# Loading q and k into all 128 partitions at once, and a reordered first head pair, in a bucketed attention, soft MoE and tanh feed-forward kernel

## Chip, cores and metric

The kernel runs on one core of one Trainium2 chip. The metric is the device time of one execution in microseconds (us). A profile of one execution stands beside the timed runs. Lower is better.

## What is computed

Three stages follow each other. The first is the one that the change touches: attention with 2 x 8 heads, 768 tokens and head size 64, in which a query sees only the keys of its own bucket. A bucket is the sign pattern of six projections.

```python
q_bits = (np.einsum('bhsd,dk->bhsk', q, proj) > 0).astype(np.int64)
k_bits = (np.einsum('bhsd,dk->bhsk', k, proj) > 0).astype(np.int64)
q_bucket = np.sum(q_bits * powers, axis=-1)
k_bucket = np.sum(k_bits * powers, axis=-1)
mask = q_bucket[:, :, :, None] == k_bucket[:, :, None, :]
scores = scale * np.matmul(q, k.transpose(0, 1, 3, 2))
scores = np.where(mask, scores, -1000000000.0)
scores = scores - np.max(scores, axis=-1, keepdims=True)
attn = np.exp(scores)
attn = attn / (np.sum(attn, axis=-1, keepdims=True) + 1e-09)
return np.matmul(attn, v).astype(np.float32)
```

Its output is fed to a soft mixture of experts (1536 tokens, 8 experts of 4 slots, weights `w1` and `w2`) and then to a feed-forward layer, `h = x @ w_in`, `(h - tanh(h)) @ w_out`. Everything is float32.

## The kernel before

**Tiling.** The 16 heads are worked in 8 pairs. A unit is one 128-token query tile of one head: 12 units in a pair, 96 in all, and the heads of the pair take turns. For a unit TensorE (PE) computes scores of 128 x 768 (`scores`, L946 and L947), VectorE (DVE) takes the row maximum (`row_max`, L716 and L719), ScalarE (ACT) the exponential (`exp_unit`, L498), PE transposes the result (`turn_probs`, L957), ACT and DVE copy it (L509, L728), and PE multiplies with v (`weigh`, L972). The float32 products are made of rounded high parts and remainders: each of q and k stands in `raw` twice, in partitions 0 to 63 and again in 64 to 127, because the tile `qk` keeps the high part in one half and the low part in the other. ACT writes high parts from all 128 partitions of `raw` (`high_k` L468, `high_q` L474). The low parts overwrite the lower half (`low_k`, `low_q`: on DVE, L664 and L670, and for one head on GpSimd, L434, in the first pair; on GpSimd after it). A copy of the high part of q goes from the upper to the lower half by a DMA (`copy_qa` L304).

**Bucket bits.** PE projects q and k of one head (`take_bits`, L929), DVE turns signs into bits (`stage_bits`, L679) and scales the key half (`scale_bits`, L746), and four DMAs of 48 KB put them as mask rows into partitions 64 to 95 of `qk` (`first_key_masks` L310 from SP's queue, `first_query_masks` L521 from ACT's). `scores` of the first tile of a head waits for `q_lo`, `k_lo`, `qa_copied` and `masks_in` of that head.

**The order at the start** is written out by hand on each engine. SP issues: k and q of head 0 into the lower half, `proj`, k and q of head 1 in both halves (L300, six loads of 192 KB), then `copy_qa(0)`, `first_key_masks(0)`, `load_v(0)` (L275), `phi` (L322), `copy_qa(1)`, `first_key_masks(1)`, `load_v(1)`, and the next pair's raw loads, two for each operand and head (L271). ACT issues k and q of head 0 into the upper half (L516), then `consts` (L526), and then works `high_k`, `high_q` and the query masks, head by head. DVE works `stage_bits(0, 0)`, `scale_bits(0)`, `low_k(0)`, `low_q(0)`, `stage_bits(0, 1)`, `scale_bits(1)`, `low_q(1)`. PE fills its start with products that nobody reads (`warm_up(n)`, L1008, n calls of two recorded matmuls each): 8, `take_bits(0, 0)`, 6, `take_bits(0, 1)`, 9, `scores(0)`, 9, and then the main loop, whose first act is `scores(1)`.

**After the attention**, SP's weight loads (`load_half`, L347) wait for progress of PE: for the scores of the last unit, for the last `weigh`, and later for the layers of the experts. The feed-forward layer waits for the last of them, and for `w_in` (L350).

Of the kernel before, what the change touches and what calls it, by code (L numbers as in the profile page):

```python
# [13 lines left out]
F32 = mybir.dt.float32  # L14
# [44 lines left out]
def bucket_attention_soft_moe_tanh_ffn(nc, q, k, v, proj, phi, w1, w2, w_in, w_out, consts, out):  # L59
# [114 lines left out]
    with ctx:  # L174
# [93 lines left out]
        def _(sp):  # L268
            def load_raw(side, h, pair):
                for r0 in (0, D):  # L270
                    sp.dma_start(raw[r0:r0 + D, side, h], (q, k)[side][pair, :, h, :]).then_inc(  # L271
                        (q_loaded, k_loaded)[side][h], 16)

# [3 lines left out]
            def place_masks(pair):  # L277

                par = pair % 2
                for h in range(2):  # L280
                    sp.wait_ge(q_hi[h], pair + 1)
                    sp.dma_start(qk[0:D, par, QA, h].bitcast(F32), qk[D:P, par, QB, h].bitcast(F32)).then_inc(
                        qa_copied[h], 16)
                    sp.wait_ge(bits_scaled, 2 * pair + h + 1)
                    for g in range(4):
                        kind, a = (KA, QA)[g // 2], g % 2
                        sp.dma_start(qk[D:D + 32, par, kind, h, a * HALF:(a + 1) * HALF].bitcast(F32),
                                     bits[32 * g:32 * g + 32, :].bitcast(F32)).then_inc(masks_in[h], 16)

# [8 lines left out]

            def first_raw(side, h, r0):
                sp.dma_start(raw[r0:r0 + D, side, h], (q, k)[side][0, :, h, :]).then_inc((q_loaded, k_loaded)[side][h], 16)  # L300

            def copy_qa(h):
# [3 lines left out]
            def first_key_masks(h):  # L306

                sp.wait_ge(bits_scaled, h + 1)
                for a in range(2):
                    sp.dma_start(qk[D:D + 32, 0, KA, h, a * HALF:(a + 1) * HALF].bitcast(F32),  # L310
                                 bits_of(0, h)[32 * a:32 * a + 32, :].bitcast(F32)).then_inc(masks_in[h], 16)

            first_raw(1, 0, 0)
            first_raw(0, 0, 0)
            sp.dma_start(proj32[:, :], proj).then_inc(c_proj, 16)
            for side in (1, 0):
                for r0 in (0, D):
                    first_raw(side, 1, r0)
            copy_qa(0)
            first_key_masks(0)  # L320
            load_v(0)
            sp.dma_start(phi8[:, :, :, :], phi).then_inc(c_phi, 16)  # L322
            copy_qa(1)
# [139 lines left out]
        def _(act):  # L463
            def high_k(pair, h):
                act.wait_ge(k_loaded[h], 32 * (pair + 1))
                if pair >= 2:
                    act.wait_ge(s_ready, UNITS * (pair - 1))
                act.activation(qk[:, pair % 2, KB, h], raw[:, 1, h], ACT.Copy).then_inc(k_hi[h], 1)  # L468

            def high_q(pair, h):  # L470
                act.wait_ge(q_loaded[h], 32 * (pair + 1))
# [42 lines left out]

            def first_raw(side):
                act.dma_start(raw[D:P, side, 0], (q, k)[side][0, :, 0, :]).then_inc((q_loaded, k_loaded)[side][0], 16)  # L516

            def first_query_masks(h):
                act.wait_ge(bits_staged, h + 1)
                for a in range(2):  # L520
                    act.dma_start(qk[D:D + 32, 0, QA, h, a * HALF:(a + 1) * HALF].bitcast(F32),  # L521
                                  bits_of(0, h)[D + 32 * a:D + 32 * a + 32, :].bitcast(F32)).then_inc(masks_in[h], 16)

            first_raw(1)
            first_raw(0)
            act.dma_start(const[:, :], consts).then_inc(c_const, 16)  # L526
# [122 lines left out]
        def _(dve):  # L649
# [267 lines left out]
        def _(pe):  # L917
            def take_bits(pair, h):

                r = 2 * pair + h  # L920
                pe.wait_ge(q_loaded[h], 32 * (pair + 1))
                pe.wait_ge(k_loaded[h], 32 * (pair + 1))
                if r:
# [324 lines left out]
```

## Time and profile before

| What | us |
|---|---|
| Median of 3 timed runs | 474.02 |
| Lowest, highest | 473.49, 475.07 |
| The profiled execution's own time | 475.77 |
| Its span in the profile | 474.0 |

| Engine | busy us | share of the span |
|---|---|---|
| PE (matmul) | 456.8 | 96% |
| PE weight loads | 365.6 | 77% |
| DVE | 349.0 | 74% |
| ACT | 349.2 | 74% |
| GpSimd (POOL) | 165.2 | 35% |

All times within the execution are counted from the start of its span. A busy PE says only that a matmul is in flight, and at the start many are fillers. So the chain of work that ended last and the order in time say more than the shares do. SPq and ACTq are the instructions by which SP and ACT issue DMAs.

### The profile page before, as it was taken

Reading aid. Unit: us, or ns where it says so; the run is one execution under the profiler, and the core shown is the slowest. Engines: PE = TensorE matmul, PEld = TensorE weight load, DVE = VectorE, ACT = ScalarE, POOL = GpSimd, SP = SyncE. Lnnn points to the kernel's source line nnn. Section 1 sums busy time; section 2 is a strip of 40 time slices with the busy share of each in tenths; the row PEclk is TensorE's granted clock in tenths of the full one; section 3 lists DMA queues with packets and bytes.
Section 4 is the critical chain, followed back from the end, with each engine's and each line's share of the span. In section 5 each row is a group of like instructions: output and inputs, shape, how many; then the busy total and the mean of one; then the engine's idle time right before and its main releaser. Section 6 shows DMA issues by size and latency. Waiting matters only on the chain.

```text
span 474.0 us, 9908 instructions
## 1 busy us (share of the span) xinstructions
PE 456.8 (96%) x3573; PEld 365.6 (77%) x3573; DVE 349.0 (74%) x775; ACT 349.2 (74%) x669; POOL 165.2 (35%) x225
## 2 busy tenths in 40 slices
PE   6999999999999999999998999889999999999996
PEld 4879889888898888888997424466687888888885
DVE  2587786776867768677674427449999999999992
ACT  3398797887978878788773118058899999999961
POOL 1053351543515434255000010005565474447430
PEclk8899999999999999999999999999999999999999
DMA  8816728457284581822917999980000200020002
GB/s 182 251 35 151 250 46 247 135 139 256 46 248 138 129 266 44 229 70 67 370 45 273 384 388 387 386 314 0 1 1 0 83 8 2 0 88 2 1 1 89
DMA packets 33841, 68.18 MB, mean 144 GB/s; under 512 B 3328, under 2 KB 5504, under 8 KB 33792
## 3 DMA queue, kind: packets, MB, share of 16 engines
q1 hardware_dynamic: 33296, 66.80, 44.5%
q10 hardware_dynamic: 496, 0.74, 0.7%
q8 instruction: 29, 0.48, 0.4%
q14 instruction: 20, 0.16, 0.1%
HBM read 58.09 MB, written 3.15 MB: 129 GB/s over the span
## 4 chain that ended last, share of the span: by engine, by line
PE 89%; DMA 4%; DVE 4%; ACT 1%; issue 1%; SPq 1%; DVEq 0%; ACTq 0%
PE b L972 15%; PE b L957 13%; PE b L1146 9%; PE b L946 9%; PE b L1147 9%; PE b L1148 9%; PE b L947 7%; DMA ring_b<-in_w 3%; PE b L1070 3%; PE b L929 3%; PE b L986 2%; PE b L1133 2%; PE b L1110 2%; DMA raw<-in_q 1%; PE b L1008 1%; PE b L988 1%
## 5 line engine op out<-in xcount | busy, mean ns | idle before, releaser
L716 DVE TENSOR_REDUCE st<-b 128x1 f32<-128x768 f32 x96 | 91.5, 953 | 60.7 <-PE b L947 60.7
L455 POOL TENSOR_TENSOR uu<-uu,sq 128x256 f32<-128x256 f32 x94 | 76.1, 832 | 107.4 <-ACT uu L574 107.4
L498 ACT ACTIVATE probs<-b,st 128x768 f32<-128x768 f32 x96 | 95.0, 989 | 17.3 <-DVE st L719 14.2
L509 ACT ACTIVATE pt<-b 128x512 f32<-128x512 f32 x96 | 56.9, 592 | 35.0 <-PE b L957 35.0
L957 PE MATMUL b<-const,probs 128*128 128x128 f32 x576 | 78.6, 273 | 0.5 <-ACT pt L509 0.5
L1146 PE MATMUL b<-woh,gh 128*128 128x512 f32 x192 | 75.4, 393 | 1.0 <-DVE gl_b L846 0.7
L946 PE MATMUL b<-qk 96*128 96x384 f32 x192 | 74.0, 386 | 1.0 <-ACT probs L498 1.0
L1147 PE MATMUL b<-wol,gh 128*128 128x512 f32 x192 | 74.8, 390 | 0.0
L957 PEld LDWEIGHTS b<-const,probs 128*128 128x128 f32 x576 | 66.7, 141 | 5.9 <-issue 0.9
L947 PE MATMUL b<-qk 128*128 128x384 f32 x192 | 65.3, 340 | 0.0
L415 POOL TENSOR_TENSOR qk<-raw,qk 64x256 fp32r<-64x256 f32 x42 | 29.5, 727 | 96.9 <-ACT qk L468 96.9
L1148 PE MATMUL b<-woh,gl_b 128*128 128x512 f32 x128 | 49.8, 389 | 0.0
L1146 PEld LDWEIGHTS b<-woh,gh 128*128 128x128 f32 x192 | 36.1, 188 | 11.6 <-issue 4.0
L946 PEld LDWEIGHTS b<-qk 96*128 96x128 f32 x192 | 36.5, 190 | 9.2 <-issue 7.9
L868 DVE COPY_PREDICATED gg<-mk,th 128x512 f32<-128x512 int32 x48 | 42.9, 893 | 0.0
L728 DVE COPY pt<-b 128x256 f32<-128x256 f32 x96 | 40.4, 421 | 2.1 <-PE b L957 2.1
L1147 PEld LDWEIGHTS b<-wol,gh 128*128 128x128 f32 x192 | 36.0, 188 | 7.2
L408 POOL TENSOR_TENSOR qk<-raw,qk 64x256 fp32r<-64x256 f32 x42 | 29.4, 723 | 25.9 <-ACT raw L479 25.9
L972 PE MATMUL b<-pt,vn_odd 128*64 128x128 f32 x576 | 36.7, 277 | 0.5 <-ACT pt L509 0.5
L972 PEld LDWEIGHTS b<-pt,vn_even 128*64 128x64 f32 x576 | 30.9, 137 | 7.7 <-issue 5.8
L972 PE MATMUL b<-pt,vn_even 128*64 128x128 f32 x576 | 36.7, 277 | 0.0
L972 PEld LDWEIGHTS b<-pt,vn_odd 128*64 128x64 f32 x576 | 31.0, 137 | 7.3 <-issue 4.7
(129 smaller groups left out, 801.7 us busy)
## 6 DMA issues: line engine op xcount, KB each, us to landing
ring<-in_w SPq DMA_DIRECT2D x16, 1024.0 KB, 8.9
ring_b<-in_w SPq DMA_DIRECT2D x13, 1024.0 KB, 11.5
raw<-in_k SPq DMA_DIRECT2D x31, 192.0 KB, 3.9
raw<-in_q SPq DMA_DIRECT2D x31, 192.0 KB, 4.2
wo_raw<-in_w_out SPq DMA_DIRECT2D x1, 4096.0 KB, 15.0
win<-in_w_in SPq DMA_DIRECT2D x4, 1024.0 KB, 14.2
qk<-qk SPq DMA_DIRECT2D x16, 192.0 KB, 2.6
ring_x<-in_w SPq DMA_DIRECT2D x3, 1024.0 KB, 9.5
```

The costliest lines, as they stand in the source:

```text
L455: ins = pool.tensor_tensor(uu[:, r, cols], uu[:, r, cols], sq[:, r, cols], ALU.mult)
L498: act.activation(probs[:, h].rearrange("p (a n) -> p a n", a=2), score[h][:, :].rearrange("p (a n) -> p a n", a=2)[:, :, 0:HALF], ACT.Exp, ...
L509: act.activation(pt[:, n % 2, h, 0:PT_A], ptp[:, 0:PT_A], ACT.Copy).then_inc(pt_a, 1)
L716: dve.tensor_reduce(neg, score[h][:, :].rearrange("p (a n) -> p a n", a=2)[:, :, 0:HALF], AX.XY, ALU.max, negate=True).then_inc(max_done, 1)
L868: dve.copy_predicated(gg[:, r], mk[:, r].bitcast(I32), th[:, r]).then_inc(cp_done, 1)
L946: pe.matmul(dst, qk[0:96, par, QA, h, t * P:(t + 1) * P], qk[0:96, par, KA, h, cols], start=True, stop=False)
L947: ins = pe.matmul(dst, qk[:, par, QB, h, t * P:(t + 1) * P], qk[:, par, KB, h, cols], start=False, stop=True)
L957: ins = pe.transpose(ptp[:, t * P:(t + 1) * P], probs[:, h, t * P:(t + 1) * P], ident[:, :])
L972: ins = pe.matmul(ox[64 * h:64 * h + 64, 0:P], vn[par][:, h, kt, :], pt[:, n % 2, h, kt * P:(kt + 1) * P], start=(kt == 0), stop=(kt == TI ...
L1146: pe.matmul(ob[s], gh[:, J % NG, tok], woh[:, j, :], start=(j == 0), stop=False)
L1147: pe.matmul(ob[s], gh[:, J % NG, tok], wol[:, j, :], start=False, stop=False)
L1148: ins = pe.matmul(ob[s], gl[J % NG][:, tok], woh[:, j, :], start=False, stop=(j == FT - 1))
```

## The change

The host lays q and k out with their 64 rows twice, so that one DMA fills the 128 partitions of `raw[:, side, h]`: 384 KB in one transfer in place of two of 192 KB. The semaphores `q_loaded` and `k_loaded` count 16 for each load instead of 32. For the first pair ACT no longer loads upper halves; it issues `proj`, then `consts`. SP issues k and q of head 0, then of head 1, then `copy_qa(0)`, `first_key_masks(0)`, `copy_qa(1)`, `first_key_masks(1)`, and only then `load_v(0)`, `load_v(1)`, `phi` and the next pair's loads. DVE stages and scales head 1's bits ahead of `low_q(0)`. PE's filler calls go from 6, 9, 9 to 5, 4, 4. Two helpers only name the mask addresses.

```diff
         def _(sp):
             def load_raw(side, h, pair):
-                for r0 in (0, D):
-                    sp.dma_start(raw[r0:r0 + D, side, h], (q, k)[side][pair, :, h, :]).then_inc(
-                        (q_loaded, k_loaded)[side][h], 16)
+                sp.dma_start(raw[:, side, h], (q, k)[side][pair, :, h, :]).then_inc((q_loaded, k_loaded)[side][h], 16)
...
-            first_raw(1, 0, 0)
-            first_raw(0, 0, 0)
-            sp.dma_start(proj32[:, :], proj).then_inc(c_proj, 16)
-            for side in (1, 0):
-                for r0 in (0, D):
-                    first_raw(side, 1, r0)
+            for h in range(2):
+                for side in (1, 0):
+                    load_raw(side, h, 0)
             copy_qa(0)
             first_key_masks(0)
-            load_v(0)
-            sp.dma_start(phi8[:, :, :, :], phi).then_inc(c_phi, 16)
             copy_qa(1)
             first_key_masks(1)
...
+            load_v(0)
             load_v(1)
+            sp.dma_start(phi8[:, :, :, :], phi).then_inc(c_phi, 16)
             next_raw(1)
...
-            first_raw(1)
-            first_raw(0)
+            act.dma_start(proj32[:, :], proj).then_inc(c_proj, 16)
             act.dma_start(const[:, :], consts).then_inc(c_const, 16)
...
             stage_bits(0, 0)
             scale_bits(0)
             low_k(0)
-            low_q(0)
             stage_bits(0, 1)
             scale_bits(1)
+            low_q(0)
             low_q(1)
...
             warm_up(8)
             pe.wait_ge(c_proj, 16)
             take_bits(0, 0)
-            warm_up(6)
+            warm_up(5)
             take_bits(0, 1)
-            warm_up(9)
+            warm_up(4)
             scores(0)
-            warm_up(9)
+            warm_up(4)
             pe.wait_ge(c_const, 16)
...
     def turned(a):
-        return np.ascontiguousarray(a.reshape(PAIRS, 2, S, D).transpose(0, 3, 1, 2))
+        t = a.reshape(PAIRS, 2, S, D).transpose(0, 3, 1, 2)
+        return np.ascontiguousarray(np.concatenate((t, t), axis=1))
```

## Rows read from the trace of the kernel before

**Rows 1.** The page: PE's busy time, and the shares of the chain by engine.
```profile
PE 456.8 (96%) x3573; PEld 365.6 (77%) x3573; DVE 349.0 (74%) x775; ACT 349.2 (74%) x669; POOL 165.2 (35%) x225
PE 89%; DMA 4%; DVE 4%; ACT 1%; issue 1%; SPq 1%; DVEq 0%; ACTq 0%
```

**Rows 2.** By stretch: busy us (instructions) of each engine, granted clock, DMA share, GB/s.
```profile
0.00:20.00 20.00, 15.92 (x93) 13.40 (x94) 6.34 (x13) 5.63 (x7) 2.21 (x6) 0.83 0.83 215
20.00:60.00 40.00, 38.99 (x380) 33.43 (x378) 30.09 (x79) 33.09 (x65) 14.85 (x21) 1.00 0.54 151
100.00:140.00 40.00, 39.97 (x405) 34.90 (x404) 29.17 (x77) 32.14 (x65) 14.69 (x23) 1.00 0.63 175
260.00:270.00 10.00, 9.34 (x82) 5.56 (x83) 4.47 (x11) 1.56 (x3) 0.00 (x0) 1.00 1.05 387
```

**Rows 3.** The chain, in order of time: start us, us, what.
```profile
4.56 6.07 DMA raw<-in_q
10.68 1.50 PE b L929 x8
12.19 3.79 PE b L1008 x18
16.69 2.01 PE b L1008 x18
294.17 14.59 DMA ring_b<-in_w
```

**Rows 4.** SP's own waits, 200 to 330 us: us in total, times, longest.
```profile
SPq L347 <- PE b L947: 19.7, 1, 19.7
```

**Rows 5.** By stretch at the start and half microseconds, columns as in rows 2.
```profile
2.00:3.00 1.00, 1.00 (x7) 1.00 (x6) 0.00 (x0) 0.09 (x1) 0.00 (x0) 1.00 0.80 224
5.00:6.00 1.00, 0.00 (x0) 0.00 (x0) 0.00 (x0) 0.78 (x1) 0.00 (x0) 1.00 1.06 226
9.00:10.00 1.00, 0.66 (x4) 0.36 (x2) 1.00 (x3) 0.02 (x1) 0.00 (x0) 0.50 1.03 232
13.00:14.00 1.00, 1.00 (x7) 1.00 (x7) 1.00 (x2) 0.00 (x0) 0.00 (x0) 0.50 1.06 406
15.50:16.00 0.50, 0.50 (x6) 0.50 (x6) 0.00 (x0) 0.00 (x0) 0.00 (x0) 1.00 1.08 117
```

**Rows 6.** DMA issues of 0 to 40 us: issues, KB each, median us to landing.
```profile
qk<-qk SPq DMA_DIRECT2D x4, 192.0 KB, 3.2
qk<-bits SPq DMA_DIRECT2D x10, 48.0 KB, 2.0
vn_even<-in_v SPq DMA_DIRECT2D x1, 384.0 KB, 3.3
...
const<-in_consts ACTq DMA_DIRECT2D x1, 145.0 KB, 5.8
...
qk<-bits_h SPq DMA_DIRECT2D x2, 48.0 KB, 2.6
```

**Rows 7.** Order in time, 0 to 25 us: start us, us, engine, line, operation.
```profile
0.99 3.78 PE L1008 MATMUL b<-x 128*128 128x128 f32 x16 [0.99 <-POOL x L432]
6.54 0.84 ACT L474 ACTIVATE qk<-raw 128x768 fp32r<-128x768 f32 x1 [0.76 <-DMA raw<-in_q]
6.85 0.85 PE L929 MATMUL b<-raw,proj 64*32 64x384 f32 x8 [2.07 <-DMA proj<-in_proj]
8.05 0.62 DVE L679 TENSOR_SCALAR bits<-b,const 128x384 fp32r<-128x384 f32 x1 [7.13 <-DMA const<-in_consts]
8.70 1.24 ACTq L521 DMA_DIRECT2D qk<-bits  x2
9.08 1.22 SPq L310 DMA_DIRECT2D qk<-bits  x2
9.85 0.94 DVE L670 SCALAR_TENSOR_TENSOR qk<-raw,qk 64x768 fp32r<-64x768 f32 x1
12.90 0.35 DVE L746 TENSOR_SCALAR bits_h<-bits_h 64x384 fp32r<-64x384 f32 x1
15.73 0.42 PE L946 MATMUL b<-qk 96*128 96x384 f32 x1
18.45 0.42 PE L946 MATMUL b<-qk 96*128 96x384 f32 x1
21.75 0.44 PE L946 MATMUL b<-qk 96*128 96x384 f32 x1 [0.99 <-ACT probs L498]
24.79 0.53 PE L929 MATMUL b<-raw,proj 64*32 64x384 f32 x4
```

**Rows 8.** Landing of the copy of q's high part, issues at 11.6 us.
```profile
DMA to landing us min/median/max: 3.8/3.8/3.8
```

More of the change, by code:

```diff
@@ L254, in bits_of, with mask_rows, mask_source @@
             return bits_h1 if (pair, h) == (0, 1) else bits
+        def mask_rows(par, kind, h, a):
+            return qk[D:D + 32, par, kind, h, a * HALF:(a + 1) * HALF].bitcast(F32)
+        def mask_source(pair, h, side, a):
+            first = D * side + 32 * a
+            return bits_of(pair, h)[first:first + 32, :].bitcast(F32)
         joined_before = [0]
@@ L284, in place_masks @@
                     sp.wait_ge(bits_scaled, 2 * pair + h + 1)
[L285 to L288, printed above, removed]
+                    for side, kind in ((0, KA), (1, QA)):
+                        for a in range(2):
+                            sp.dma_start(mask_rows(par, kind, h, a), mask_source(pair, h, side, a)).then_inc(
+                                masks_in[h], 16)
             def next_raw(pair):
@@ L297, in next_raw @@
                     load_raw(0, h, pair)
-            def first_raw(side, h, r0):
-                sp.dma_start(raw[r0:r0 + D, side, h], (q, k)[side][0, :, h, :]).then_inc((q_loaded, k_loaded)[side][h], 16)
             def copy_qa(h):
@@ L309, in first_key_masks @@
                 for a in range(2):
-                    sp.dma_start(qk[D:D + 32, 0, KA, h, a * HALF:(a + 1) * HALF].bitcast(F32),
-                                 bits_of(0, h)[32 * a:32 * a + 32, :].bitcast(F32)).then_inc(masks_in[h], 16)
-            first_raw(1, 0, 0)
-            first_raw(0, 0, 0)
-            sp.dma_start(proj32[:, :], proj).then_inc(c_proj, 16)
-            for side in (1, 0):
-                for r0 in (0, D):
-                    first_raw(side, 1, r0)
+                    sp.dma_start(mask_rows(0, KA, h, a), mask_source(0, h, 0, a)).then_inc(masks_in[h], 16)
+            for h in range(2):
+                for side in (1, 0):
+                    load_raw(side, h, 0)
             copy_qa(0)
             first_key_masks(0)
-            load_v(0)
-            sp.dma_start(phi8[:, :, :, :], phi).then_inc(c_phi, 16)
             copy_qa(1)
@@ L464, in high_k @@
             def high_k(pair, h):
-                act.wait_ge(k_loaded[h], 32 * (pair + 1))
+                act.wait_ge(k_loaded[h], 16 * (pair + 1))
                 if pair >= 2:
@@ L470, in high_q @@
             def high_q(pair, h):
-                act.wait_ge(q_loaded[h], 32 * (pair + 1))
+                act.wait_ge(q_loaded[h], 16 * (pair + 1))
                 if pair >= 2:
@@ L513, in copy_ot @@
                 act.activation(xt[:, n % LT], ox[:, 0:P], ACT.Copy).then_inc(ot_copied, 1)
-            def first_raw(side):
-                act.dma_start(raw[D:P, side, 0], (q, k)[side][0, :, 0, :]).then_inc((q_loaded, k_loaded)[side][0], 16)
             def first_query_masks(h):
@@ L520, in first_query_masks @@
                 for a in range(2):
-                    act.dma_start(qk[D:D + 32, 0, QA, h, a * HALF:(a + 1) * HALF].bitcast(F32),
-                                  bits_of(0, h)[D + 32 * a:D + 32 * a + 32, :].bitcast(F32)).then_inc(masks_in[h], 16)
-            first_raw(1)
-            first_raw(0)
+                    act.dma_start(mask_rows(0, QA, h, a), mask_source(0, h, 1, a)).then_inc(masks_in[h], 16)
+            act.dma_start(proj32[:, :], proj).then_inc(c_proj, 16)
             act.dma_start(const[:, :], consts).then_inc(c_const, 16)
@@ L920, in take_bits @@
                 r = 2 * pair + h
-                pe.wait_ge(q_loaded[h], 32 * (pair + 1))
-                pe.wait_ge(k_loaded[h], 32 * (pair + 1))
+                pe.wait_ge(q_loaded[h], 16 * (pair + 1))
+                pe.wait_ge(k_loaded[h], 16 * (pair + 1))
                 if r:
```

## The prediction

> **What bounds the kernel now.** I read the page first. PE is busy for 96% of the span and carries 89% of the chain, DMA 4% [rows 1]. Next I read busy time by stretch. From 100 to 140 us PE is busy 39.97 of 40 us at full clock, and from 20 to 60 us 38.99 [rows 2]: once the attention runs nothing but PE's own work counts, and no load of q or k is waited for. The first 20 us are another stage, with PE at 15.92 us and a mean granted clock of 0.83 [rows 2]. The chain there shows what bounds it: the last load of q and k lands 6.07 us after its issue, at 10.64 us. Then come 1.50 us of `take_bits`, 3.79 us of filler, `scores(0)`, 2.01 us of filler, and the main loop [rows 3]. Its first score matmul starts at 18.45 us [rows 7]. The one other place where DMA is on the chain is a weight load of 14.59 us after 294 us [rows 3], with the DMA engines saturated at 387 GB/s [rows 2]. SP starts that stream when the last scores are done, after a wait of 19.7 us [rows 4]. It starts earlier by as much as the attention does, its bytes stay the same, and so a gain at the start reaches the end of the kernel whole. The whole effect is read from one number: when does `scores(1)` start, 18.45 us before.
>
> **The loads.** In the first 10 us the core moves 224 to 232 GB/s while the DMA engines are busy throughout (share 1.03 to 1.06) [rows 5]. These transfers write 64 partitions each. When v is loaded, into 128 partitions, the same engines at the same share move 406 GB/s [rows 5], and the weight stream holds 387 [rows 2]. Bytes do not change: four operands of 384 KB, 145 KB of constants, 8 KB of proj [rows 6], together 1.73 MB. Traffic starts just after 2.0 us [rows 5]; I take 2.1. v takes 3.3 us from issue to landing [rows 6]: about 1.4 to its first byte by that same start, 1.0 for 393 kB at 406 GB/s, and the rest for other traffic and the completion, of which I give 0.6 to the completion. For 387 GB/s the last load (q of head 1) lands at 2.1 + 4.5 + 0.6 = 7.2 us, against 10.64. The q of head 0 has 0.94 MB up to its end: 2.1 + 2.4 + 0.6 = 5.1 us, against 6.5 [rows 7]. The same sum at 235 GB/s for the old layout, with some 0.3 MB of copies and masks in between, gives 2.1 + 8.6 = 10.7, which is what the trace has. Bounds for the new rate are 232 and 406: the last load lands at 10.2 or 7.0 us. I take 387 because it is the rate of an unbroken stream into 128 partitions.
>
> The Trainium skill, "SBUF — State Buffer", section "Door 1: The DMA port swizzle", says that partitions 0 to 63 reach only half of the DMA ports, and that two transfers to the two halves run one after the other. The 232 GB/s of the trace lies near its 218 for half the ports. "DMA: Bandwidth & Descriptors", section "Where 436 GB/s comes from", speaks for a smaller gain: loads from HBM are bound near 358 GB/s. By that the last load would land 0.4 us later; the measured 387 decides.
>
> SP issues four loads in place of six and proj, some 0.6 us each, and ends near 3.3 us; this lies under the transfers. The constants had to queue behind ACT's two loads and landed 5.8 us after their issue [rows 6]; DVE's first staging waited for them, to 8.05 us [rows 7]. Now they are second on ACT's queue. With traffic shared between two queues they land near 5 us (estimate: 1.4 plus v's 3.3), before the bits need them.
>
> **The path to `scores(1)`.** Head 0: q lands at 5.1. ACT's `high_q(0)` takes 0.84 and PE's `take_bits` 0.85, both to 5.95; staging 0.62 plus a handover gives 6.65 [rows 7]. ACT then issues two query masks, 1.24 us, to 7.9 and does `high_k(1)` and `high_q(1)`, 2 x 0.84, to 9.6 [rows 7]. SP, having issued `copy_qa(0)` and the two key masks (1.22), waits for that: `copy_qa(1)` 9.6 to 10.1, the key masks to 11.3, the last issued at 10.7. It lands 2.6 us later, at 13.3 [rows 6]; the copy at 9.6 + 3.8 = 13.4 [rows 8]. Bounds for these: 2.0 to 2.6 for a mask, 3.2 to 3.8 for the copy [rows 6, 8], which with the loads at 406 gives 12.6 for the earliest. The other branch ends before: loads at 7.2, `take_bits(0, 1)` 1.50 at half clock [rows 3], staging 0.62 and scaling 0.35 [rows 7], 9.7 in all; DVE's `low_q(0)` and `low_q(1)`, 0.94 each [rows 7], end at about 11.6. So `scores(1)` may start at 13.4.
>
> **`scores(0)`** needs `low_q(0)`, which the change puts behind the staging of head 1. Queued behind that staging's wait for PE are both `low_q` on DVE, and `scores(0)` waits for the first. It ends at 9.7 + 0.94 = 10.6, where head 0's masks (issued 7.6, landed 10.2 to 10.4) would allow about the same. `scores(0)` starts near 10.6 instead of 15.73 [rows 7] and is done by 12.0 even at half clock. This reorder costs nothing on the path: `scores(1)` comes later anyway, and the exponential of unit 0 is not awaited by it.
>
> **The fillers.** 11 calls fewer, 22 recorded matmuls of some 0.11 us at full clock (2.01 us for 18) or 0.21 at half (3.79 for 18) [rows 3]. The four calls ahead of `scores(0)` end at 8.7 + 1.7 = 10.4 even at half clock and so hold nothing; the old nine would have ended at 12.5 and held it. The last four end at 12.0 + 1.7 = 13.7 at half clock, 12.4 at full. So PE is ready at 13.4 or 13.7.
>
> **What moves behind.** `load_v(0)`, `load_v(1)`, `phi` are issued from 11.4 to 13.1, the next pair's four loads to 15.6. v and phi are 1.05 MB, k and q of head 0 another 0.79: at 387 GB/s from 12.8 all have landed by 18.2. The first readers are ACT and `take_bits(1, 0)`, 24.79 before [rows 7], 19.8 then; `weigh(0)` comes after it. The cover is 1.6 us; if it were gone, PE would wait for the difference. In later pairs four issues replace eight and nothing waits for them: zero. They could cost or save little either way, as PE is idle for 0.03 of 40 us [rows 2].
>
> **The clock.** Granted clock falls from full to 0.50 (1.2 GHz) after 8.5 us, after PE had sat idle for 2.07 us ahead of `take_bits` [rows 7]; it is 0.50 from 9 to past 14 us and full (2.4 GHz) again in the stretch from 15.5 [rows 5], after filler work without a gap from 12.19 [rows 3]. In the changed kernel PE has two smaller gaps (9.7 to 10.6, and up to 1 us before 13.4) where before it had unbroken filler. If the clock is full, the path ends at 13.4: 18.4 - 13.4 = 5.0 us gained, 469.0. If it is at half when the main loop starts, `scores(1)` starts at 13.7 and itself takes 0.7 more, and the row maximum and exponential behind it come later by that; the wait of 0.99 us before 21.75 [rows 7] covers the other half-rate work. Gain 4.0, 470.0. I take 4.3 us, between the two and nearer to the second, since before the clock stayed low with gaps of this kind. The bounds are 3.0 (half clock for 6 us: 0.3 + 0.7 + 2 x 0.5) and 5.8 (start at 12.6).
>
> The sum against the profiled execution is 475.77 - 4.3 = 471.5; its own time lies 1.75 above the median. Against the median it is 474.02 - 4.3 = 469.7.
>
> **Rivals.**
> 1. *The loads are no faster*: what holds 232 GB/s is the start of all traffic or the HBM source, not the number of partitions. For it: the 387 and 406 come from other arrays. Against it: engine share is already full at 232. Head 1 lands at about 10.0, `take_bits` ends 11.5, bits are staged and scaled 12.5, masks issued to 13.7 and landed 15.7; fillers end near 16.2. Gain 2.2, 471.8. Chance 0.10.
> 2. *Half clock through the ramp*. The gaps keep the clock at 0.50 for some 10 us after `scores(1)`. The first 4 us cost 0.7, each further one 0.5, 3.7 in all, and 0.3 for the later start: gain 1.0, 473.0. For it: 0.50 stood for over 5 us before with PE busy 0.66 in a sample microsecond [rows 5]. Against it: it came back under continuous work, and the ramp is nearly that. Chance 0.08.
> 3. *Slower*: the same mechanism lasting longer. At 12 us of half clock the gain of 5.0 is gone (0.3 + 0.7 + 8 x 0.5), and from there it decides; at 17 us it is 2.5 worse than nothing, 476.5. Place: the first units of pair 0, with fillers too few and too scattered to bring the clock back. Against it: full clock everywhere from 20 us on [rows 2]. Chance 0.04.
>
> The Trainium skill, "TensorE: Matmul & The Clock Gate", section "Part 1: The HAM clock gate", says that TensorE starts at half clock, is given the full one by sustained work and falls back after idling. By that rule the removed fillers are what brings rivals 2 and 3 about; the trace agrees as to the fall, which came after 2.07 us of idle.
>
> **How the numbers follow.** Forecast case (fast loads, either clock at the first scores) 0.76, its own span 468.4 to 471.0; rivals 0.10, 0.08, 0.04; something else that hides the gain 0.02. The range from 468.4 to 472.0 holds the forecast case but for 0.06 and rival 1 but for 0.03, some 0.8. A measurement of this kernel can tell about 0.3%, 1.4 us. Faster by more than that, below 472.6: the forecast case, nearly all of rival 1, and a little of rival 2, 0.88. Within it: the rest of rival 2 and the 0.02, 0.08. Slower: 0.04.
>
> **What would show it.** DMA near 390 GB/s from 3 to 6 us; the last q load of head 1 landed near 7.2; `take_bits(0, 1)` at 7 to 8; `scores(0)` near 10.6, `scores(1)` near 13.5; the same distance from there to 24.79's counterpart; the last weight stream and the end earlier by the same 4 to 5 us. Wrong if `take_bits(1, 0)` waits for raw, if the loads stay at 230 GB/s, if the granted clock in the first units is 0.5 for long, or if the main attention is shorter or longer than before.

## The result and the profile after

The changed kernel takes 472.98 us (median of 15 runs, 472.31 to 473.71) against 475.07 for the kernel before (15 runs, 473.39 to 476.25). The ratio is 0.9959, interval 0.9946 to 0.9972: 2.1 us faster, about half of the 4.3 us forecast, and 1.0 us above the forecast range of 468.4 to 472.0. The spans of the two profiled executions differ by 2.5 us (474.0 and 471.5). One execution of a later experiment (e10, 747.99 us) was disturbed and is left out of its range below.

The page of the changed kernel, busy times and chain by engine, has the same picture as [rows 1]:

```profile
PE 454.9 (96%) x3551; PEld 364.0 (77%) x3551; DVE 349.6 (74%) x775; ACT 349.2 (74%) x669; POOL 165.0 (35%) x225
PE 88%; DMA 4%; DVE 4%; ACT 1%; issue 1%; SPq 0%; DVEq 0%; ACTq 0%
```

By stretch (columns as in [rows 2, 5]), the loads and then the clock:

```profile
3.00:4.00 1.00, 1.00 (x7) 1.00 (x6) 0.00 (x0) 0.27 (x1) 0.00 (x0) 1.00 0.97 362
4.00:5.00 1.00, 0.78 (x4) 0.48 (x3) 0.00 (x0) 0.83 (x1) 0.00 (x0) 1.00 1.09 390
7.00:8.00 1.00, 0.44 (x4) 0.25 (x3) 1.00 (x2) 0.00 (x0) 0.00 (x0) 1.00 0.73 166
...
11.00:12.00 1.00, 0.00 (x0) 0.00 (x0) 1.00 (x3) 0.00 (x0) 0.00 (x0) 0.76 0.93 194
14.00:15.00 1.00, 1.00 (x7) 1.00 (x7) 0.92 (x2) 0.01 (x1) 0.00 (x0) 0.50 0.90 338
18.00:19.00 1.00, 0.86 (x6) 0.62 (x4) 0.96 (x2) 1.00 (x3) 0.00 (x0) 0.83 1.01 345
```

Loads into 128 partitions move 362 to 390 GB/s. The pairs of half loads moved 226 to 232 in the rows shown before [rows 5], and 218 to 277 in the other microseconds from 3 to 10 us of that profile. The second three rows show the granted clock falling during 11 to 12 us and coming back during 18 to 19.

The order in time, which answers to [rows 7]. In the changed kernel L940 and L941 are `scores`, L923 `take_bits`, L1002 the fillers, L740 `scale_bits`, L664 `low_q`, L433 GpSimd's `low_k(1)`.

```profile
5.21 0.84 ACT L473 ACTIVATE qk<-raw 128x768 fp32r<-128x768 f32 x1 [0.20 <-DMA raw<-in_q]
8.60 0.85 PE L923 MATMUL b<-raw,proj 64*32 64x384 f32 x8 [1.16 <-DMA raw<-in_q]
9.10 1.80 POOL L433 TENSOR_TENSOR qk<-raw,qk 64x768 fp32r<-64x768 f32 x1 [8.16 <-ACT qk L467]
10.17 0.95 DVE L740 TENSOR_SCALAR bits_h<-bits_h 64x384 fp32r<-64x384 f32 x1
11.04 1.81 DVE L664 SCALAR_TENSOR_TENSOR qk<-raw,qk 64x768 fp32r<-64x768 f32 x2
...
12.04 0.69 PE L940 MATMUL b<-qk 96*128 96x384 f32 x1 [1.50 <-DVE qk L664]
13.49 1.91 PE L1002 MATMUL b<-x 128*128 128x128 f32 x8
15.05 0.67 PE L940 MATMUL b<-qk 96*128 96x384 f32 x1
22.05 0.85 PE L923 MATMUL b<-raw,proj 64*32 64x384 f32 x8
```

Three marks tell the story: `scores(0)` starts at 12.04 (15.73 before), `scores(1)` at 15.05 (18.45), `take_bits(1, 0)` at 22.05 (24.79). So 3.40 us are won up to `scores(1)`, 0.66 are lost between it and `take_bits(1, 0)`, and 2.74 remain. From that mark to the end the profiled executions take 449.2 us before and 449.4 after: the rest of the kernel is as good as unchanged. One weight load is on the chain again, 14.31 us long against 14.59 [rows 3]:

```profile
291.94 14.31 DMA ring_b<-in_w
```

### The profile page after: what moved, and what is told of

Read it like the earlier page. It is cut to its first block, busy times and chain, and to the rows that moved or that the text cites. A ratio compares the mean times of both kernels' runs of the same rounds, so it can differ in the third digit from the quotient of the medians.

```text
span 471.5 us, 9832 instructions
## 1 busy us (share of the span) xinstructions
PE 454.9 (96%) x3551; PEld 364.0 (77%) x3551; DVE 349.6 (74%) x775; ACT 349.2 (74%) x669; POOL 165.0 (35%) x225
## 4 chain that ended last, share of the span: by engine, by line
PE 88%; DMA 4%; DVE 4%; ACT 1%; issue 1%; SPq 0%; DVEq 0%; ACTq 0%
PE b L966 15%; PE b L951 13%; PE b L940 9%; PE b L1140 9%; PE b L1142 9%; PE b L1141 9%; PE b L941 7%; DMA ring_b<-in_w 3%; PE b L1064 3%; PE b L923 3%; PE b L980 2%; PE b L1127 2%; PE b L1104 2%; DMA raw<-in_q 1%; PE b L982 1%; PE b L1021 1%
## 5 line engine op out<-in xcount | busy, mean ns | idle before, releaser
L940 PE MATMUL b<-qk 96*128 96x384 f32 x192 | 75.3, 392 | 1.7 <-DVE qk L664 1.5
L941 PE MATMUL b<-qk 128*128 128x384 f32 x192 | 66.4, 346 | 0.0
L940 PEld LDWEIGHTS b<-qk 96*128 96x128 f32 x192 | 37.3, 194 | 10.1 <-issue 7.9
L1140 PEld LDWEIGHTS b<-woh,gh 128*128 128x128 f32 x192 | 36.0, 188 | 11.6 <-issue 4.0
L941 PEld LDWEIGHTS b<-qk 128*128 128x128 f32 x192 | 37.4, 195 | 0.0
```

Of the source, the lines that this page charges most:

```text
L940: pe.matmul(dst, qk[0:96, par, QA, h, t * P:(t + 1) * P], qk[0:96, par, KA, h, cols], start=True, stop=False)
L941: ins = pe.matmul(dst, qk[:, par, QB, h, t * P:(t + 1) * P], qk[:, par, KB, h, cols], start=False, stop=True)
L1140: pe.matmul(ob[s], gh[:, J % NG, tok], woh[:, j, :], start=(j == 0), stop=False)
```

## The experiments

Line numbers shift by a few with each edit; the tiles and shapes in a row tell the operation (`b<-x` are fillers, `b<-raw,proj` is `take_bits`, `b<-qk` is `scores`). "The clock is up" or "down" stands for 2.4 or 1.2 GHz.

Each group of runs shared one chip and its runs of the kernel before. The columns "s0", "s1" and "tb" are the starts of `scores(0)`, `scores(1)` and `take_bits(1, 0)` in the one profile of each kernel; times spread over runs, and a profile is one draw from them. "Span" is that profile's.

| Kernel | median us (lowest to highest) | ratio, interval | s0 | s1 | tb | span |
|---|---|---|---|---|---|---|
| before | 475.07 (473.39 to 476.25) | 1 | 15.73 | 18.45 | 24.79 | 474.0 |
| changed | 472.98 (472.31 to 473.71) | 0.9959, 0.9946 to 0.9972 | 12.04 | 15.05 | 22.05 | 471.5 |
| e1 loads only | 474.23 (472.17 to 475.83) | 0.9955, 0.9930 to 0.9979 | 15.64 | 18.41 | 24.74 | 473.7 |
| e2 fillers only | 474.01 (473.50 to 474.48) | 0.9950, 0.9938 to 0.9962 | 14.03 | 17.02 | 23.48 | 472.7 |
| e3 old place of `low_q(0)` | 472.11 (471.43 to 474.20) | 0.9920, 0.9905 to 0.9935 | 10.04 | 13.92 | 20.64 | 469.6 |
| e4 no last fillers | 474.09 (473.42 to 474.86) | 0.9954, 0.9942 to 0.9966 | 12.84 | 14.59 | 23.87 | 472.9 |
| e5 e3, GpSimd held back | 471.46 (470.78 to 472.14) | 0.9929, 0.9905 to 0.9953 | 10.06 | 13.59 | 21.06 | 469.2 |
| e6 before again | 475.16 (473.66 to 476.31) | 1.0007, 0.9986 to 1.0028 | 13.85 | 16.63 | 22.97 | 472.1 |
| e7 no fillers | 473.97 (473.50 to 475.31) | 0.9980, 0.9963 to 0.9997 | 12.93 | 14.69 | 23.94 | 473.1 |
| e8 old fillers | 472.24 (472.03 to 472.62) | 0.9944, 0.9925 to 0.9964 | 12.15 | 14.89 | 21.24 | 470.2 |
| e9 combined | 471.54 (470.65 to 472.02) | 0.9909, 0.9888 to 0.9929 | 10.63 | 13.99 | 20.32 | 469.5 |
| e10 before, 4 fillers more | 473.46 (473.20 to 473.85) | 0.9952, 0.9933 to 0.9970 | 13.16 | 16.13 | 22.99 | 472.1 |
| e11 changed again | 473.05 (471.48 to 474.28) | 0.9941, 0.9920 to 0.9961 | 11.95 | 14.95 | 21.48 | 469.7 |
| e12 e3 and old fillers | 472.08 (471.53 to 473.68) | 0.9932, 0.9907 to 0.9957 | 11.94 | 14.66 | 21.01 | 470.2 |
| e13 GpSimd held back alone | 472.46 (471.02 to 474.30) | 0.9946, 0.9922 to 0.9970 | 12.17 | 14.71 | 21.73 | 470.7 |
| e14 e13 and old fillers | 471.51 (470.57 to 472.97) | 0.9921, 0.9895 to 0.9946 | 11.18 | 13.91 | 20.75 | 468.8 |
| e15 combined, no gap | 470.76 (470.64 to 471.99) | 0.9905, 0.9882 to 0.9927 | 10.05 | 13.58 | 19.91 | 468.8 |

Groups: e1 to e4, e5 to e8, e9 to e12, e13 to e15; the kernel before had medians of 476.36, 475.15, 476.03 and 475.81 in them. Nearly all intervals overlap their neighbours', since the kernel before itself spreads over 3 us. So the medians carry a verdict only where they differ by 1 us or so; for the mechanism I read the marks. Between groups, ratios compare better than medians. By their ratios e1, e2 and e10, each one small edit of the kernel before, are worth as much as the whole change (0.9950 to 0.9955 against 0.9959 and 0.9941): the parts don't add up.

"Span" less "tb" is 448.9 to 449.5 us in 14 of the 17 profiles, and 448.0 to 448.2 in e5, e11 and e14. The first 25 us hold what these edits change, but not all by which two executions differ. e11 is the changed kernel once more, and from `take_bits(1, 0)` on it is 1.2 us shorter. Some 0.8 of it lies in the feed-forward layer, where PE waits for DVE at one place, 0.17 to 0.21 us in these three profiles and 0.72 to 0.76 in the other 14. What decides it was not looked into. The changed kernel, then e11:

```profile
329.13 0.47 PE L1140 MATMUL b<-woh,gh 128*128 128x512 f32 x1 [0.74 <-DVE gl_b L840]
330.96 0.47 PE L1140 MATMUL b<-woh,gh 128*128 128x512 f32 x1 [0.21 <-DVE gl_b L840]
```

**e1, loads only.** The kernel before with the wide loads, and so without ACT's loads of upper halves; everything else stands as it was. In outline:

```diff
-    for r0 in (0, D):
-        sp.dma_start(raw[r0:r0 + D, side, h], ...)
+    sp.dma_start(raw[:, side, h], ...)
...
-    first_raw(1)      # ACT
-    first_raw(0)      # ACT
```

> The kernel before with the 128-partition loads alone: old order on every engine, old fillers (6, 9, 9), proj third on SP's queue, constants first on ACT's. If the loads are the change's whole source, q of head 1 lands about 2 us earlier than 10.64 us, but nine fillers stand between take_bits(0, 1) and scores(0) and nine behind it. Theory 1 (PE's own line of take_bits, 9 fillers, scores(0), 9 fillers sets the start): scores(1) moves by just what that landing moves, to about 16.4, and the time by 2 us (ratio 0.996). Rival (fillers are what the loads uncover, and a clock that is kept lets them run at 0.11 in place of 0.21 us): scores(1) near 14.5, ratio 0.992. Second rival: with fillers unbroken the clock is full from 15 us on and none is lost in the ramp.

Its executions fell apart, into 472.2 to 473.0, 474.2 to 474.4 and 475.5 to 475.8. The profiled one, of the longest, looks like this, PE only:

```profile
6.05 1.50 PE L924 MATMUL b<-raw,proj 64*32 64x384 f32 x8 [1.28 <-DMA proj<-in_proj]
...
11.78 4.16 PE L1003 MATMUL b<-x 128*128 128x128 f32 x18
18.41 0.42 PE L941 MATMUL b<-qk 96*128 96x384 f32 x1
```

`take_bits` takes 1.50 us, the nine fillers 4.16: everything up to 15.6 us runs at half speed, so that in this execution fast loads bring nothing and s1 is 18.41, as before. Neither theory had this. By the medians e1 is still 2.1 us below the kernel before on its chip, the 0.996 of theory 1; no execution near its median or below was profiled. It seems that what the loads uncover depends on a clock that differs from run to run.

**e2, fillers only.** The kernel before with 5, 4, 4.

```diff
-            warm_up(6)
+            warm_up(5)
             take_bits(0, 1)
-            warm_up(9)
+            warm_up(4)
             scores(0)
-            warm_up(9)
+            warm_up(4)
```

> The kernel before with fillers 5, 4, 4 alone. Theory 1: take_bits(0, 1) ends at 12.2 as before, head 0's masks are in, scores(0) starts 2.1 us earlier near 13.7; scores(1) then waits for head 1's masks, which land near 16.5, against 18.45; the clock is still at half then and the ramp loses some 0.7: ratio 0.997 to 0.998. Rival: the clock comes back at 15.5 anyway since PE is almost gapless, and all 2 us are gained: 0.996. Slower than before would show that the fillers did more than wait.

scores(0) comes at 14.03, near theory 1's 13.7. scores(1) comes at 17.02, 1.4 us earlier than in the first profile, but behind its fillers and not, as theory 1 had it, behind a wait for masks. The ratio, 0.9950, is below that of either theory. In this kernel fewer fillers shorten a line that is mostly fillers.

**e3, the old place of `low_q(0)`.**

```diff
             low_k(0)
+            low_q(0)
             stage_bits(0, 1)
             scale_bits(1)
-            low_q(0)
             low_q(1)
```

> The changed kernel with low_q(0) put back ahead of head 1's bits on DVE. Theory 1: scores(0) was held by low_q(0), which ended at 12.04 us; now it ends near 9.1, scores(0) starts when head 0's masks and the copy are in and PE has done its fillers, near 10.6, and scores(1) near 13.9, when head 1's masks land: 1.5 us less than the changed kernel, ratio to before 0.993. Head 1's staging is not later, as it waits for PE until 9.5 anyway. Rival: the clock falls all the same and rises no earlier, so that more of the ramp runs at half: 0.5 us less than the changed kernel at most.

```profile
9.21 1.82 POOL L433 TENSOR_TENSOR qk<-raw,qk 64x768 fp32r<-64x768 f32 x1 [8.28 <-ACT qk L467]
9.67 1.58 DVE L740 TENSOR_SCALAR bits_h<-bits_h 64x384 fp32r<-64x384 f32 x1
10.04 0.42 PE L940 MATMUL b<-qk 96*128 96x384 f32 x1 [0.20 <-DMA qk<-bits]
...
13.92 0.41 PE L940 MATMUL b<-qk 96*128 96x384 f32 x1 [2.04 <-DMA qk<-bits_h]
```

As theory 1 had it: scores(0) waits for head 0's masks at 10.04 and scores(1) for head 1's at 13.92. The ratio is 0.9920 (at most 0.9935) against the changed kernel's 0.9959 (at least 0.9946), so the reorder did cost something, 1.9 us by the two ratios. In the profile the clock is up; two of the six runs are longer (473.13 and 474.20). The second row is new to the argument: a scaling of 0.35 us [rows 7] took 1.58 and ended 0.2 us after GpSimd's subtraction.

**e4, no fillers behind `scores(0)`.**

```diff
             scores(0)
-            warm_up(4)
```

> The changed kernel without the four fillers behind scores(0), which took 1.71 us at half clock. Theory 1: scores(1) starts near 13.9 in place of 15.39, when head 1's masks are in, and the whole is up to 1.5 us less than the changed kernel, ratio to before 0.993. Rival: the fillers keep or bring back the clock; without them half clock lasts longer into the ramp and 0.7 us or more of it is lost again, or the time is unchanged.

```profile
14.59 0.66 PE L940 MATMUL b<-qk 96*128 96x384 f32 x1
15.05 0.52 PE L941 MATMUL b<-qk 128*128 128x384 f32 x1
15.37 0.52 PE L940 MATMUL b<-qk 96*128 96x384 f32 x1
...
20.61 0.52 PE L941 MATMUL b<-qk 128*128 128x384 f32 x1
...
22.95 0.34 PE L941 MATMUL b<-qk 128*128 128x384 f32 x1
```

The rival: scores(1) is early, 14.59, but the score matmuls follow each other at 0.32 us until past 20.6, where full clock has 0.18, and take_bits(1, 0) comes at 23.87. The stretch from s1 to tb is 9.28 us against 6.34 before and 7.00 in the changed kernel. The four fillers take 1.56 us in the changed kernel (13.49 to 15.05; the 15.39 of the expectation is where their last row ends, not where scores(1) starts) and bring back 2.3. In this profile the clock was down already at `take_bits(0, 0)` (1.50 us), which it was not in the changed kernel's (0.85). The fairer comparison is e2: both `take_bits` take 1.50 there too, it has the four fillers, and s1 to tb is 6.46 us. The medians don't tell: 0.9954 is the changed kernel's ratio within the interval.

**e5, GpSimd held back.** e3 and one wait.

```diff
             pool.wait_ge(k_hi[1], 1)
+            pool.wait_ge(bits_scaled, 2)
```

> As e3_lowq_first (the changed kernel, low_q(0) ahead of head 1's bits), and GpSimd's low_k(1) held back until scale_bits(1) is done. In e3 the 0.35 us scaling took 1.58 us and ended 0.15 us after GpSimd's subtraction did. Theory: the two engines get in each other's way, so that the scaling takes 0.35 again, the key masks of head 1 are issued 0.9 to 1.2 us earlier and scores(1) starts at 13.0 in place of 13.9: ratio to before 0.002 below e3's 0.992. Rival: the scaling is slow for another reason (its own input, the DMA that reads the tile's other half) and stays near 1.6, or low_k(1), now ending near 11.9, takes the place of the masks: no change against e3.

```profile
9.69 0.35 DVE L741 TENSOR_SCALAR bits_h<-bits_h 64x384 fp32r<-64x384 f32 x1
10.20 2.38 POOL L434 TENSOR_TENSOR qk<-raw,qk 64x768 fp32r<-64x768 f32 x1 [9.26 <-DVE bits_h L741]
13.59 0.41 PE L941 MATMUL b<-qk 96*128 96x384 f32 x1 [1.69 <-DMA qk<-bits_h]
21.06 0.85 PE L924 MATMUL b<-raw,proj 64*32 64x384 f32 x8 [1.07 <-DMA raw<-in_q]
```

The scaling is back at 0.35 us, and GpSimd's 1.80 became 2.38, beside `low_q(1)` on DVE. scores(1) gains 0.33 of the 0.9 expected, and the ratio, 0.9929, is not below e3's 0.9920. The last row names the next bound: `take_bits(1, 0)` now waits for the raw loads that the change moved behind v and phi.

**e6, the kernel before again.** No edit.

> The kernel before, unchanged, for a second profile of its start. Its times fall into two groups, near 473.5 and near 476.4 us, and the one profile has 474.0 of span. Theory: the groups differ in when TensorE's clock rises and falls in the first 20 us: in a run near 476.4 the fillers and take_bits last 0.21 us and more each up to scores(0), scores(0) starts at 17 to 18 us and scores(1) near 20.5. Rival: the groups differ later, in the DMA-bound stage, and the start is as in the first profile, scores(1) at 18.4 within 0.3.

This profile caught one of the faster executions: s1 at 16.63, 1.82 us earlier than in the first profile, with a span 1.9 us shorter. No execution near 476.4 was profiled, but these two executions of the same kernel differ by what they differ in before 17 us, which speaks against the rival. Whether a run near 476.4 looks as the theory has it stays open.

```profile
7.92 2.92 PE L1008 MATMUL b<-x 128*128 128x128 f32 x12
...
11.82 2.28 PE L1008 MATMUL b<-x 128*128 128x128 f32 x18
16.63 0.41 PE L946 MATMUL b<-qk 96*128 96x384 f32 x1
```

The nine fillers ahead of `scores(0)` take 2.28 us here, 3.79 in the first profile [rows 3]; the six ahead of them take 2.92 here and 2.04 there. Both executions had a stretch at half clock, at different times.

**e7, no fillers** but the first eight: 0, 0, 0 in the place of 5, 4, 4.

> The changed kernel with no fillers but the first eight (0, 0, 0 in place of 5, 4, 4). Theory 1 (the path is in the loads, masks and low parts; fillers only stand in it when the clock is at half): scores(1) at 13.9, the ramp at half clock, 0.5 us less than the changed kernel or the same, ratio 0.994 to 0.996. Rival (fillers are what brings the clock up): half clock lasts beyond 20 us, each further us costs 0.5, and it is slower than the changed kernel by 1 us or more, ratio 0.998 or above.

The rival: the ratio is 0.998 against 0.9944 for e8 on the same chip, 1.7 us between the medians. In this profile too `take_bits(0, 0)` takes 1.50 us. The score matmuls keep their distance of 0.32 us until past 20.7, and s1 to tb takes 9.25 us.

**e8, the old fillers 6, 9, 9** in the changed kernel.

> The changed kernel with the old fillers 6, 9, 9. Theory 1: take_bits(0, 1) ends at 9.4 to 10.1, nine fillers at half take 3.8 and at full 2.0 us, scores(0) starts at 13 to 14, then nine more: scores(1) at 15 to 18, and the time is that of the loads alone, ratio 0.9955, 1 us or so above the changed kernel's. Rival: the fillers pay for themselves by a clock that is full from the first scores on, and the time equals the changed kernel's.

Here the rival was right: the ratio is 0.9944, the changed kernel's within the intervals. There are 22 more recorded fillers, and all seven runs lie between 472.03 and 472.62. In the profile the fillers run at 0.12 us, the clock is never seen down after 5 us, and s1 to tb is 6.35 us. Yet scores(0) is no earlier than in the changed kernel: it waits for `low_q(0)` until 12.15, although the clock is up and q of head 1 had landed by 7.7. The scaling, ready at 9.28, ends only after GpSimd's subtraction.

```profile
9.21 1.81 POOL L433 TENSOR_TENSOR qk<-raw,qk 64x768 fp32r<-64x768 f32 x1 [8.27 <-ACT qk L467]
9.28 1.94 DVE L740 TENSOR_SCALAR bits_h<-bits_h 64x384 fp32r<-64x384 f32 x1
...
12.15 0.44 PE L940 MATMUL b<-qk 96*128 96x384 f32 x1 [1.38 <-DVE qk L664]
12.97 2.17 PE L1002 MATMUL b<-x 128*128 128x128 f32 x18
14.89 0.42 PE L940 MATMUL b<-qk 96*128 96x384 f32 x1
```

**e9, combined.** e5 with fillers 6, 6, 9 and, on SP, the next pair's loads ahead of `load_v(1)` and `phi`.

```diff
             load_v(0)
+            next_raw(1)
             load_v(1)
             sp.dma_start(phi8[:, :, :, :], phi)...
-            next_raw(1)
```

> The changed kernel with low_q(0) ahead of head 1's bits, GpSimd's low_k(1) behind scale_bits(1), fillers 6, 6, 9, and the next pair's raw loads ahead of load_v(1) and phi. In e5 take_bits(1, 0) waited 1.07 us for q of head 0, issued behind v, v and phi. Theory: that wait goes, scores(1) starts near 13.5 with the clock up in every run, and the time lies 0.5 to 1 us below e5: ratio 0.990 to 0.991. Rival: take_bits(1, 0) is held for another reason, or a later wait takes the place: e5's time.

`take_bits(1, 0)` no longer waits and comes at 20.32. The median is that of e5, with a ratio of 0.9909 against 0.9929, because the kernel before was longer on this chip; the two intervals overlap. q of head 1 landed at 8.49 in this profile. The median is 1.5 us below e11's on the same chip.

**e10, four fillers more at the start of the kernel before**, and nothing else.

```diff
             pe.wait_ge(x_zeroed, 1)
-            warm_up(8)
+            warm_up(12)
```

> The kernel before with 12 fillers in place of 8 at the very start, so that PE is busy to about 6.5 us instead of 4.77, and the gap of 2.1 to 2.4 us ahead of take_bits(0, 0) nearly closes; nothing else changed. Theory (the gap decides whether the clock is up during the 24 fillers that follow, and that is why the kernel before has times near 473.5 and near 476.4): times gather near 473.5, the median 1.5 us lower, ratio 0.997. Rival (the two groups come from elsewhere): same spread and median, ratio 1.0.

```profile
0.99 4.99 PE L1008 MATMUL b<-x 128*128 128x128 f32 x24 [0.99 <-POOL x L432]
6.91 0.85 PE L929 MATMUL b<-raw,proj 64*32 64x384 f32 x8 [0.93 <-DMA proj<-in_proj]
7.69 1.60 PE L1008 MATMUL b<-x 128*128 128x128 f32 x12
...
11.13 2.27 PE L1008 MATMUL b<-x 128*128 128x128 f32 x18
```

The theory held. PE's gap ahead of `take_bits(0, 0)` is 0.93 us in place of 2.07 [rows 7], every filler behind it runs at full speed, and all runs but the one of 747.99 lie within 0.7 us, at the fast end of what the kernel before does. This one number, with a ratio of 0.9952, is worth as much as the whole change.

**e11, the changed kernel again.** No edit.

> The changed kernel, unchanged, beside the others of this call. Ratio 0.996 as before, times from 472.3 to 473.7; its profile may show another moment of the clock's fall than 11.8 us.

The median is the same; the spread is wider, 471.48 to 474.28. q of head 1 landed 0.5 us earlier than in the first profile, by 8.10, but scores(0) again waits for `low_q(0)`, until 11.95. The four fillers behind it take 1.91 us by their rows, as in the first profile.

**e12, e3 and the old fillers.**

> The changed kernel with both the old DVE order (low_q(0) ahead of head 1's bits) and the old fillers 6, 9, 9. It is the fourth corner beside the changed kernel, e3 (old order, new fillers) and e8 (new order, old fillers). Theory: with the clock up the nine fillers take 2.2 us and end as the masks of head 1 land, so scores(1) starts at 13.9 as in e3, in every run: 471.4 to 471.9 us without e3's slow runs, ratio 0.992. Rival: the fillers now stand in the path and it equals e8, 472.2.

This one is inconclusive. In its profile q of head 1 landed late, at 9.1, so that scores(0) came at 11.94 and nine fillers stood behind `take_bits`. Four runs are near 471.9, two near 473.5.

**e13, GpSimd held back alone**, DVE order and fillers as changed.

> The changed kernel with one wait more: GpSimd's low_k(1) behind scale_bits(1). DVE order and fillers as changed. In its profile the scaling took 0.95 us, 1.46 to 1.94 in its relatives with the clock up, and low_q(0), on which scores(0) waits, is queued right behind it. If that meeting is what made scores(0) late, scaling takes 0.35, scores(0) starts 0.6 to 1.5 us earlier, PE's gap before it shrinks and so does the stretch at half clock: 0.7 to 1.5 us less than the changed kernel, ratio 0.993. If instead the position of low_q(0) behind head 1's staging is the loss, most of it stays: ratio 0.995 to 0.996, scores(0) near 11.4.

```profile
10.90 0.35 DVE L741 TENSOR_SCALAR bits_h<-bits_h 64x384 fp32r<-64x384 f32 x1
11.18 3.44 DVE L665 SCALAR_TENSOR_TENSOR qk<-raw,qk 64x768 fp32r<-64x768 f32 x2
11.40 2.40 POOL L434 TENSOR_TENSOR qk<-raw,qk 64x768 fp32r<-64x768 f32 x1 [10.46 <-DVE bits_h L741]
14.71 0.42 PE L941 MATMUL b<-qk 96*128 96x384 f32 x1 [0.67 <-DVE qk L665]
```

The scaling is at 0.35 us, but the meeting has only moved: the two `low_q` took 3.44 us in place of 1.81, and scores(1) waits for the second. scores(0), at 12.17, is not earlier. The few fillers leave the clock open: `take_bits(0, 0)` took 1.51 us in this profile, and PE came to `take_bits(0, 1)` only at 9.24, so this one draw does not test the wait by itself. The ratio, 0.9946, lies between the two expectations, and the runs spread over 3.3 us.

**e14, the same with the old fillers.**

> As e13 with the old fillers 6, 9, 9 as well (e8_old_fillers plus the wait). With the clock up in every run fillers take 2.2 us each time. If the clock is the larger part of the loss, this and e8 stay together near 472.2 or lower, and e13, with few fillers, keeps a spread of 2 us. If the meeting on DVE and GpSimd is the larger part, this one lies 0.7 us below e8 at 471.5: scores(0) near 11.0, scores(1) near 13.9.

```profile
9.91 0.35 DVE L741 TENSOR_SCALAR bits_h<-bits_h 64x384 fp32r<-64x384 f32 x1
10.18 3.44 DVE L665 SCALAR_TENSOR_TENSOR qk<-raw,qk 64x768 fp32r<-64x768 f32 x2
11.18 0.45 PE L941 MATMUL b<-qk 96*128 96x384 f32 x1
```

This and e8 are the clean pair, with the clock up in both profiles. The wait on GpSimd brings scores(0) from 12.15 to 11.18, scores(1) from 14.89 to 13.91 and `take_bits(1, 0)` from 21.24 to 20.75. The median, 471.51, is 0.7 us below e8's as the second theory put it, but on another chip, and the intervals of the ratios (0.9921 and 0.9944) overlap. Both things seem to count. It has two runs near 473 nonetheless, for which no profile stands.

**e15, combined, no gap**: e9 with fillers 9, 7, 6, 8.

> e9_combined with fillers 9, 7, 6, 8 in place of 8, 6, 6, 9, to leave PE no gap of 0.5 us ahead of take_bits(0, 0) and a shorter one ahead of take_bits(0, 1). If the clock is up in e9 in every run already, nothing changes: ratio 0.991. If some of e9's runs of 471.8 to 472.0 had it down, the median falls by 0.5.

```profile
13.58 0.42 PE L941 MATMUL b<-qk 96*128 96x384 f32 x1 [0.79 <-DMA qk<-bits_h]
...
19.91 0.85 PE L924 MATMUL b<-raw,proj 64*32 64x384 f32 x8
```

This is the lowest median, 470.76: 5 us below the kernel before on its chip, and 2.2 to 2.3 below the changed kernel's medians on other chips. By the ratio, 0.9905 against e9's 0.9909, closing the gap changed nothing that can be told. Four of six runs lie within 0.15 us.

## Where the prediction was right, and where it was wrong

**The bound and the direction: right.** The effect is that of the first 25 us, handed on to the end whole (449.2 and 449.4 us behind `take_bits(1, 0)`). The main attention and the last weight stream did not change.

**The rate of the loads: right; the landing of the last: mis-sized.** 362 to 390 GB/s were forecast as 387, and q of head 0 landed at 5.21 for 5.1. By 7 us the transfers are nearly through (166 GB/s from 7 to 8), as forecast, but the last load was complete only at 8.56, not 7.2. In the other profiles of kernels with these issue times it was 7.6 to 9.1. The 0.6 us that I gave to a completion is 0.5 to 2. The sum by which I checked the old layout, 2.1 + 8.6 = 10.7, had left a completion out. What sets it stays open: the copy and the masks of head 0 are in the queues then, and holding them back was not tried. As the next paragraph shows, scores(0) did not hang on it.

**"This reorder costs nothing on the path": wrong**, and it is the step that failed. It said that scores(0) would start at 10.6, held by `low_q(0)` as much as by masks. It started at 12.04, and the half-clock case of the forecast shows that this is the miss up to scores(1): that case had scores(0) at 10.6, fillers from 12.0 to 13.7 and scores(1) at 13.7. Measured are 12.04, fillers from 13.49 and scores(1) at 15.05, so that the 1.4 us by which scores(0) was late are still there at the end.

The error is in the 0.35 us of the scaling [rows 7], which stands on DVE ahead of `low_q(0)`. At its new place it falls into GpSimd's `low_k(1)` and took 0.95. In the changed order it ends 0.2 us after GpSimd's subtraction in every profile without the wait on GpSimd, whenever q of head 1 landed: at 11.12 (landing 8.56), in e11 at 11.03 (8.10), in e8 at 11.22 (7.7 or before). scores(0) then starts at 12.04, 11.95 and 12.15. So an earlier landing alone brings nothing. Without GpSimd beside DVE, scores(0) would have started near 11.4 in the first profile (an estimate: scaling from 10.17 for 0.35, `low_q(0)` for 0.94). With the place of `low_q(0)` restored (e3) scores(0) starts at 10.04, as the masks allow; with GpSimd held back and the clock up (e14) at 11.18. I had costed every moved instruction by its duration where it stood before and had not asked what runs on the neighbour engine where it stands now. In the kernel before, this row of the order in time has GpSimd's subtraction done by 12.70, when the scaling starts at 12.90 [rows 7]:

```profile
10.90 1.80 POOL L434 TENSOR_TENSOR qk<-raw,qk 64x768 fp32r<-64x768 f32 x1 [9.97 <-ACT qk L468]
```

The Trainium skill, "SBUF — State Buffer", section "Who interferes with whom", says that DVE and GpSimd share a pair of ports by an exclusive lock for some pairs of instructions. That the scaling ends just after GpSimd does (e3: 11.25 and 11.03) agrees. So do the changed kernel, e2, e4, e6, e7, e8, e10 and e11, where it ends 0.20 to 0.23 us after it.

**Masks and copy of head 1: right and idle.** They landed at 12.4 (copy, 9.78 + 2.6) and 13.6 (last mask, 11.73 + 1.9), forecast 13.4. But PE came to scores(1) only at 15.05: 1.45 us of scores(0) and 1.56 of four fillers at half clock, starting at 12.04. The wait that I took for the last was not. In e3, e5, e9 and e15, where scores(0) is early and the clock up, it is the last, at 13.6 to 14.0: the path of the forecast exists, but not in the changed kernel.

**The clock: right in its size.** The half clock cost 0.66 us between s1 and tb (0.7 forecast). Ahead of s1 it made the fillers 0.7 us longer (1.56 for 0.86) and scores(0) too (1.45 for 0.79). The forecast had these rates, but held the fillers as filling a wait, so that they counted for only 0.3 us. They are in the path as soon as the wait is shorter than they are, and with scores(0) late it was.

**The sum.** Forecast 5.0 or 4.7 up to scores(1), measured 3.40; less 0.66 makes 2.74; less 0.2 up to the landing of the last weights, 2.5 between the spans. The remaining 0.4 to the medians' 2.1 is spread between executions, and part of the agreement is luck: against e6's profile of the kernel before the same marks gain 1.58 and 0.92. It was not in the forecast that times of the kernel before spread from 473.4 to 476.9: its first three runs had shown 474.02 as the median where fifteen gave 475.07. Against that median the forecast gain gives 470.8, still below what was measured. (The range's lower end, 468.4, is not its own sum either: 474.02 less the bound of 5.8 is 468.2. That changes nothing here.)

**The rivals.** "No faster loads" did not occur. "Half clock through the ramp" did in part here, and in full in e4 and e7, priced at 0.5 us for a microsecond: 9.28 us for a stretch that takes 6.35 at full clock. "Slower" did not occur in any run of these kernels; the nearest is e7, ratio 0.998. "What moves behind" costs nothing in the changed kernel, but its cover was thinner than the 1.6 us of the text: with s1 at 13.59 `take_bits(1, 0)` already waits 1.07 us.

## What to carry over

Where fillers keep TensorE's clock up, settle first that they do so in every run, and judge a kernel's start by several executions: one profile is one draw, and here executions of one kernel differ by 3 us. Cost a moved instruction together with what runs beside it at its new place, above all when DVE and GpSimd meet. A wide load shortens a start only so far as the engine behind it is free when the data land: e1, with nine fillers at half clock in the way, gained nothing in its profile, though 2.1 us in its median.

## What the hardware showed beyond that

**The granted clock of a row can miss a state.** In e4 the row for 18 to 20 us says 1.00, while the score matmuls stand 0.32 us apart (384 columns at 1.2 GHz) where the same line has 0.18 us later on. The first 16 fillers take 3.78 us, 0.24 each, at a stated 1.00 in both kernels [rows 7], where later ones take 0.12. It seems that what is listed are falls from full clock, and a run that never had it shows none. The distance between equal matmuls tells.

```profile
18.00:20.00 2.00, 2.00 (x10) 1.90 (x10) 1.23 (x3) 1.05 (x4) 0.00 (x0) 1.00 1.01 372
```

**Four more fillers at the very start, and the spread is gone.** PE's gap ahead of `take_bits(0, 0)` was 2.07 us in the kernel before (2.42 in e6) and 0.93 in e10; with the first the executions spread over 3 us, with the second over 0.7. The same edit lengthened PE's first busy stretch, from 3.78 to 4.99 us, so which of the two counts isn't told apart. The gap alone doesn't decide: in the changed kernel and its variants with the same first 16 fillers it is 0.40 to 0.94 us, and `take_bits(0, 0)` took 0.85 us behind it in eight profiles and 1.50 in three (e4, e7, e13).

**DVE and GpSimd take turns here.** A scaling of 0.35 us took up to 1.94, GpSimd's subtraction of 1.80 took 2.38 to 2.40, and two `low_q` of 1.81 took 3.44. It is waiting, and no common slowdown: of those two `low_q` in e13 the first took 0.94 us as ever and the second 2.57, ending 0.8 us after GpSimd's subtraction did (14.62 and 13.80). So what counts is what is already running beside an instruction when it starts. Only the pairs of instructions seen here stand behind this.
